# Attention by pairs of heads: when and by whom the queries' second copy is made

### What does this kernel compute?

```python
batch, n_heads, seq, head_dim = (4, 8, 576, 64)
...
scores = scale * np.matmul(q, k.transpose(0, 1, 3, 2))
thresh = np.max(scores, axis=-1, keepdims=True) - tau
scores = np.where(scores >= thresh, scores, -1000000000.0)
scores = scores - np.max(scores, axis=-1, keepdims=True)
attn = np.exp(scores)
attn = attn / (np.sum(attn, axis=-1, keepdims=True) + 1e-09)
return np.matmul(attn, v).astype(np.float32)
```

### Which lines change?

The DMA copies only the bodies (512 columns of each head) and waits for the two body activations alone, not for the tails. ScalarE writes the tails of both copies, the second copy's first. SyncE's program is put in another order: in a pair's step it sends the next pair's second copy, loads the next pair's values, loads queries and keys two pairs ahead, and stores the pair before.

```diff
--- before.py
+++ after.py
@@ -434,9 +434,9 @@
                     sp.dma_start(v_tail[rows, par, cols], pair[h, BODY:S, :]).then_inc(s_v[par], 16)
 
             def second_copy(hp, par):
-                sp.wait_ge(s_xhi, q_highs(hp + 1))
-                sp.dma_start(q1T[B_ROWS, par, 0:S].bitcast(F32), q1T[A_ROWS, par, 0:S].bitcast(F32)).then_inc(s_dup[par], 16)
-                sp.dma_start(q1T[A_ROWS, par, TAIL_B:].bitcast(F32), q1T[B_ROWS, par, TAIL_B:].bitcast(F32)).then_inc(s_dup[par], 16)
+                sp.wait_ge(s_xhi, q_highs(hp) + 2)
+                for to, of, cols in ((B_ROWS, A_ROWS, slice(0, BODY)), (A_ROWS, B_ROWS, slice(BODY_B, BODY_B + BODY))):
+                    sp.dma_start(q1T[to, par, cols].bitcast(F32), q1T[of, par, cols].bitcast(F32)).then_inc(s_dup[par], 16)
 
             def store_pair(hp, par):
                 sp.wait_ge(s_x, (hp + 1) * NU)
@@ -470,18 +470,31 @@
                                  ).then_inc(s_small, 16)
             load_expert(0, 0)
             load_expert(0, 1)
-            with sp.Fori(1, HP // 2) as g:
-                for par in range(2):
-                    hp = g * 2 + par
-                    sp.wait_ge(s_xfull, (hp - 1) * FILLS)
-                    sp.wait_ge(s_khl, hp - 1)
-                    load_heads(sp, q_h, q_raw, hp, par)
-                    load_heads(sp, k_h, k_raw, hp, par)
-                    second_copy(hp - 1, 1 - par)
-                    sp.wait_ge(s_pv, (hp - 1) * NU)
-                    load_v(hp, par)
-                    store_pair(hp - 2, par)
+            def load_qk(hp, par):
+                sp.wait_ge(s_xfull, (hp - 1) * FILLS)
+                sp.wait_ge(s_khl, hp - 1)
+                load_heads(sp, q_h, q_raw, hp, par)
+                load_heads(sp, k_h, k_raw, hp, par)
+
+            def values(hp, par):
+                sp.wait_ge(s_pv, (hp - 1) * NU)
+                load_v(hp, par)
+
+            def during(hp, par):
+                second_copy(hp + 1, 1 - par)
+                values(hp + 1, 1 - par)
+                load_qk(hp + 2, par)
+                store_pair(hp - 1, 1 - par)
+
+            load_qk(2, 0)
+            second_copy(1, 1)
+            with sp.Fori(0, (HP - 4) // 2) as g:
+                during(g * 2 + 1, 1)
+                during(g * 2 + 2, 0)
+            during(HP - 3, 1)
             second_copy(HP - 1, 1)
+            values(HP - 1, 1)
+            store_pair(HP - 3, 1)
             for half in range(2):
                 sp.wait_ge(w_sp[half], 1)
                 load_expert(1, half)
@@ -1096,6 +1109,8 @@
                 elif use == "tails":
                     for h in range(2):
                         act.copy(kT[:, par, h, BODY:S], bankx[:, TAILS[h]])
+                    for h, (rows, body, tail) in enumerate(HEADS):
+                        act.activation(q1T[HEADS[1 - h][0], par, tail], bankx[rows, TAILS[2]], ACT.Copy, scale=SCALE)
                     for rows, body, tail in HEADS:
                         act.activation(q1T[rows, par, tail], bankx[rows, TAILS[2]], ACT.Copy, scale=SCALE).then_inc(s_xhi, 1)
                 else:
```

### What does the profiler show before the change?

The page is one execution under the profiler, slowest core; times in us unless marked ns, Lnnn a source line. Parts: engine busy times, 40 slices in busy tenths (PEclk is TensorE's granted clock), DMA queues, the critical chain, the costliest instruction groups (busy, mean ns, idle before and its releaser), DMA issues.

```text
span 1166.2 us, 21515 instructions
## 1 busy us (share of the span) xinstructions
PE 1073.6 (92%) x6925; PEld 939.9 (81%) x6926; DVE 492.9 (42%) x1254; ACT 383.7 (33%) x726; POOL 474.7 (41%) x617
## 2 busy tenths in 40 slices
PE   6788888888888949999999999999999999999996
PEld 5677777777777827888888888898989989898995
DVE  7657677656766762222322323360312214031110
ACT  6556566555666631111111112330211102021110
POOL 4566557543333328588769995110101010010000
PEclk9989899888989959999999999999999999999999
DMA  7322222222222527946355545100101010010000
GB/s 220 69 52 51 51 60 68 63 62 51 51 55 62 170 66 274 319 141 228 121 193 180 189 144 171 40 15 19 37 10 46 1 38 16 18 36 9 19 1 27
DMA packets 111522, 100.36 MB, mean 86 GB/s; under 512 B 81728, under 2 KB 81728, under 8 KB 110976
## 3 DMA queue, kind: packets, MB, share of 16 engines
q1 hardware_dynamic: 98496, 71.01, 20.6%
q0 software_dynamic: 4880, 16.00, 4.4%
q10 hardware_dynamic: 8112, 12.89, 3.5%
HBM read 73.43 MB, written 22.03 MB: 82 GB/s over the span
## 4 chain that ended last, share of the span: by engine, by line
PE 73%; SPq 8%; issue 7%; DVE 5%; DMA 3%; POOL 2%; ACT 1%; DVEq 0%; POOLq 0%; ACTq 0%
PE scores L1021 6%; PE scores L1023 6%; PE scores L1022 6%; PE scores L935 4%; PE scores L937 4%; PE ptr L935 4%; PE scores L936 4%; PE ptr L937 4%; PE ptr L936 4%; SPq L420 3%; PE pvo L819 3%; PE bankx L935 3%; PE pvo L935 3%; PE bankx L937 3%; PE pvo L937 3%
## 5 line engine op out<-in xcount | busy, mean ns | idle before, releaser
L729 POOL DMA_INDIRECT out<-xm x18 | 17.7, 984 | 356.7 <-DVE xm L1570 356.7
L1244 DVE TENSOR_SCALAR_CACHE_REDUCE s_neg<-scores 128x576 f32<-128x576 f32 x144 | 108.2, 751 | 97.9 <-PE scores L786 97.0
L1217 ACT ACTIVATE hTc<-scores 128x384 fp32r<-128x384 f32 x96 | 46.9, 492 | 254.1 <-PE scores L1023 249.1
L1022 PE MATMUL scores<-xnT,w_hl 128*128 128x384 f32 x384 | 129.3, 337 | 0.0
L1023 PE MATMUL scores<-xnT,w_hl 128*128 128x384 f32 x384 | 129.3, 337 | 0.0
L1021 PE MATMUL scores<-xnT,w_hl 128*128 128x384 f32 x384 | 129.3, 337 | 0.0
L659 POOL TENSOR_TENSOR w_hl<-w_raw,w_hl 128x4096 fp32r<-128x4096 f32 x14 | 126.8, 9058 | 1.1
L1066 ACT COPY pT<-ptr 128x512 f32<-128x512 f32 (+1 forms) x144 | 92.8, 644 | 86.2 <-PE ptr L797 53.8
L1059 ACT ACTIVATE e_sb<-s_neg,negm 128x576 f32<-128x576 f32 x144 | 112.3, 780 | 4.5 <-DVE s_neg L1244 2.9
L785 PE MATMUL scores<-kT,q1T 128*128 128x288 f32 x320 | 110.0, 359 | 3.5 <-ACT q1T L1108 3.5
L1253 DVE SCALAR_TENSOR_TENSOR p_two<-s_neg,thr,e_sb 128x576 f32<-128x576 f32 x128 | 106.4, 831 | 2.9 <-ACT e_sb L1059 2.4
(11 more groups left out here) (229 smaller groups left out, 2286.0 us busy)
## 6 DMA issues: line engine op xcount, KB each, us to landing
w_raw<-in_moe_w SPq DMA_DIRECT2D x16, 2048.0 KB, 9.6
w_raw<-in_moe_w_ch SPq DMA_DIRECT2D x4, 2048.0 KB, 9.0
y_sorted<-y_sb ACTq DMA_DIRECT2D x25, 256.5 KB, 3.2
x_sorted<-ring SPq DMA_DIRECT2D x23, 256.0 KB, 5.3
xg<-x_sorted ACTq DMA_DIRECT2D x23, 256.0 KB, 5.4
q1T<-q1T SPq DMA_DIRECT2D x30, 144.0 KB, 2.4
q_raw<-in_q SPq DMA_DIRECT2D x32, 128.0 KB, 2.5
v_raw<-in_v SPq DMA_DIRECT2D x32, 128.0 KB, 2.3
```

Source lines behind the costliest of these rows:

```text
L1022: pe.matmul(o, w_hi, xnT[:, 0, c, :], start=False, stop=False)
L1244: dve.tensor_scalar(s_neg[:, i % 3, :].rearrange("p (a c) -> p a c", a=2), scores[:, (par + i) % 2, :, 0:HALF], -1.0, None, ALU.mult, ALU.min,
```

### How fast was the old version?

| | before |
|---|---|
| median of 3 runs | 1170.86 us (1170.64 to 1171.15) |
| the profiled execution's own time | 1168.11 us |
| its span | 1166.2 us |
| TensorE busy | 1073.6 us, 92% |
| VectorE busy | 492.9 us, 42% |
| ScalarE busy | 383.7 us, 33% |
| GpSimd busy | 474.7 us, 41% |
| mean granted TensorE clock | 0.963 |

### What did the forecast say?

The prediction took the order of the engines' turns to bind, not one engine's work: 3.0 us in each of 15 pairs is 45 us, plus 2 us for the clock, 47 us, giving 1124 us, range 1108 to 1141 us.

### Faster or slower?

The kernel now needs 5.1% less time.

| | before | after |
|---|---|---|
| median | 1170.79 us (4 runs) | 1110.66 us (1109.55 to 1111.31, 4 runs) |
| ratio, 95% interval | | 0.9485 (0.9469 to 0.9501) |
| profiled span | 1166.2 us | 1107.8 us |
| TensorE busy | 1073.6 us | 1049.6 us |
| mean granted clock | 0.963 | 0.985 |

The kernel became 60.1 us faster. Of the 58.4 us by which the two profiled spans differ, 24.0 us are busy time of TensorE, which executes the same 6925 matmuls in less time, and 34.4 us are time in which it stood idle.

A forecast was written before the change was run, and what follows sets the result against it.

The forecast's parts named there:

- The wait for the copy: TensorE's wait before the next pair's first score tile, for the queries' second copy, goes in 15 pairs: 3.0 us each, 45 us.
- about twenty microseconds earlier: On the DMA side, the change was to send the second copy's bodies about twenty microseconds earlier.
- Its loads of keys keep their place: GpSimd still waits for its key loads until 234.17, splits, and gives the last tile's threshold only at 236.60.
- GpSimd stands close behind: GpSimd's late threshold holds VectorE's last mask, so second-tile maxima start near 237.7 instead of 240.70: 3.0 us a pair.
- The rival named in the prediction: GpSimd's threshold and key split take up TensorE's whole wait; ScalarE's path costs 15 times 0.47 us: 1178 us; slower had chance 0.03.
- ScalarE's two additional short ends hide: ScalarE's two more short ends, 0.47 us, ahead of the two VectorE waits for, hide mostly in the wait for the threshold.
- The clock: Some of the loss from the slower clock after TensorE's stop comes back, for which 2 us were added.

### Why the prediction came true, and what it missed

**The main cause.** The gain of 60.1 us (1170.79 to 1110.66 us, ratio 0.9485, interval 0.9469 to 0.9501) comes from the order in which SyncE's one program issues its DMAs, not from dividing the copy between DMA and ScalarE. With the copy left whole, by DMA behind the tails, and only the order new (values, queries and keys, copy, store), the kernel took 1111.79 us, the same ratio. So the division isn't needed for the gain. The division alone, in the old order, wasn't run; the trace lets expect little of it, as the copy's own condition had held for 3.1 us when the copy was issued (229.38 and 232.46), behind the loads. Before, two things on the way to the next pair's tiles were late by their place alone: the second copy, which stood behind six load issues, and the keys, whose loads stood behind the store and its wait. With both put in time the two waits go together.

**The wait for the copy: right in mechanism, and in size partly by luck.** The forecast took the copy's wait away, left the keys where they were, and got 45 us (15 pairs of 3.0 us) and 2 us for the clock. With the loads put back behind the store, so that just this holds, the kernel took 1120.8 us, 50.0 us less than before. The path was right: the forecast had the second tile's maxima 5.1 us after the point where TensorE was ready for the pair's first product (232.6 to 237.7), and in that run they began 5.15 us after it (230.29 to 235.44). But two terms were off in opposite directions. There were not 15 waits to win but 13. The last pair had none before, as no loads stood ahead of its copy, and the one before the second pair stayed: 3.7 us before, 3.9 us after. That copy's DMAs stand behind the expert weights and six loads, whose issue took until 28.35 us, while its bodies were written by 17.55 us. And each pair gained more than 3.0 us: from the third pair to the fifteenth a pair took 25.2 us before (58.93 to 361.67 us in twelve pairs) and 21.7 us with the loads put back (55.41 to 315.68), which is 3.5 us. The forecast had taken its 3.0 us from one pair, in which the clock fell to 0.57; in five it fell to 0.50 and cost more. The bodies' DMAs were issued 11.9 us ahead of the pair's first product (189.79 to 201.69), not about twenty microseconds earlier than before; nothing hung on that.

**"Its loads of keys keep their place": wrong, and this is the step that failed.** The diff moves the loads of queries and keys ahead of the store. Their own conditions were long fulfilled; before, they were issued 6.8 us after the values' loads, now 2.6 us after. GpSimd, which had stood 29.9 us in 12 waits for the keys (60 to 380 us), doesn't wait for them at all now. So the last tile's threshold comes earlier: VectorE's idle time ahead of that tile's mask is 8.4 us in place of the 23.6 us with late loads, and TensorE's 5.5 us of waits for GpSimd in that run are gone. This was worth 10.1 us (1120.8 to 1110.66 us), most of the 13 us by which the time, inside the forecast range, fell below the 1124 us that were forecast. The prediction had compared the waits in the program, which are the same, and not what stands ahead of them in the queue.

**GpSimd stands close behind: right, and closer than it looked.** The forecast let GpSimd's late threshold bound the gain. With the kernel before changed only so that the copy is issued ahead of the loads, the time was 1171.76 us (ratio 1.0014, interval 0.9997 to 1.003). TensorE's 41.2 us of waits for the copy were replaced by 40.0 us of waits for GpSimd, whose keys' loads now stood behind the copy's own wait for the tails. The rival named in the prediction, a wait that only changes its name, is thus real, and what kept the change from it is that no copy that waits for the tails stands ahead of the loads.

**ScalarE's two additional short ends hide: right as far as seen.** VectorE waits longer for the queries' tails (11.8 us in 13 times, before 3.7 us in 12), but the kernel without the two additional writes took 1111.79 us against 1110.66 us. The two kernels differ also in how the copy is made, so this shows no cost of the writes, and doesn't measure it. That they hide in the wait for the threshold, as was forecast, isn't shown.

**The clock: right in direction, and a larger part of the gain than the 2 us suggest.** The forecast added 2 us for the clock; its 3.0 us a pair already held what the clock cost up to the second tile. Before, TensorE stopped for 2.7 to 3.7 us in 14 pairs. In the 4 us behind the stop the granted clock was 0.50 to 0.65 in 11 of them, and 1.00 in three (the stops that ended at 110.54, 185.55 and 311.79), though these were as long as the others (2.80, 2.88 and 2.76 us). After, with no such stop, it was 1.00 in the stretch of 60 to 330 us, where it had been 0.93. The Trainium skill, "TensorE: Matmul & The Clock Gate", Part 1, says that an idle array falls from 2.4 to 1.2 GHz; the trace agrees in 11 of the 14 stops and not in three. The 4 us behind three stops of the kernel before, with the levels 1.00, 0.50 (the 1.2 GHz level throughout) and 0.57 (columns: stretch, length, busy time of the five engines, clock, DMA share, GB/s):

```profile
110.54:114.54 4.00, 4.00 (x42) 3.66 (x42) 2.20 (x7) 1.53 (x3) 2.87 (x8) 1.00 0.00 0
...
134.19:138.19 4.00, 4.00 (x24) 3.65 (x26) 1.80 (x6) 0.59 (x1) 1.98 (x6) 0.50 0.00 0
...
235.50:239.50 4.00, 3.99 (x28) 3.64 (x30) 1.80 (x6) 0.59 (x1) 2.24 (x6) 0.57 0.00 0
```

The pairs of one kernel thus show what the clock cost. From one pair's first product to the next took 23.6 us on average where the clock held behind the stop, 25.0 us where it was 0.57, and 26.4 us where it was 0.50; after the change it took 20.9 us. By this estimate about 21 of the 60.1 us came with the clock (five pairs of 1.5 us, five of 2.8 us), and TensorE's 24.0 us less of busy time fits it.

The 60 to 330 us of the kernel before and, below it, of the changed kernel:

```profile
60.00:330.00 270.00, 233.76 (x2241) 206.72 (x2241) 185.81 (x552) 168.94 (x336) 141.61 (x339) 0.93 0.25 57
```

```profile
60.00:330.00 270.00, 257.78 (x2670) 228.24 (x2669) 227.40 (x663) 208.97 (x429) 174.10 (x393) 1.00 0.32 77
```

In the same 270 us TensorE executes 2670 matmuls instead of 2241, in 97 ns of busy time each against 104 ns. No run changed the clock alone, so the 21 us stay an estimate.

### What carries over to other kernels?

Where one engine issues several kinds of DMA in program order, each waits for all that stands ahead of it, their waits included: for each, compare the time of its issue with the time when its own condition was fulfilled, and put those first whose condition is old and whose reader is near the critical path. Do this before anything is split or given to another engine; here the order alone gave the whole gain. Look also for a case that doesn't wait: in the kernel before, the last pair, with no loads ahead of its copy, pointed at the cause. Count the waits that can go, and don't take one pair for all when the clock differs between them. And move both of two waits that lie within a few microseconds of each other, or the second takes the place of the first, as it did here (41.2 us became 40.0 us).

### What of the hardware was not expected

- A DMA whose condition isn't fulfilled holds back those behind it on the queue: SyncE issued nothing from 224.04 to 225.97, where it waited for the store's condition, and the loads, free since about 203, were issued only at 228.56, behind that store. The Trainium skill, "DMA: Bandwidth & Descriptors", in the section "Anatomy of one DMA — SWDGE (gpsimd) path", says that a wait on a semaphore takes place on the issuing sequencer, before dispatch; the trace of the SyncE queue, another path, agrees with this standstill. Without any wait, one issue took 0.5 to 0.7 us here, and the copy behind the six loads was issued 3.1 us after its condition held.
- The clock fell behind most stops of TensorE, not behind all: of stops of 2.76 to 2.88 us, three were followed by 4 us at 1.00 and others by 4 us at 0.50 or 0.57.
- GpSimd's second step of the key split (128x640, two inputs) took 2.0 us on average in the changed kernel, 1.54 us before, and VectorE's masks 0.88 us against 0.83 us (60 to 330 us). Before, VectorE stood idle during the split; now it masks a tile meanwhile, and one such mask took 1.35 us. With the loads late the split took 1.58 us again, and with the whole copy in the new order 1.82 us. The Trainium skill, "GPSIMD Engine Reference", section "Specifications", names the SBUF interfaces as shared with VectorE; the two durations agree with that, though no run here tried it alone, and what it costs the kernel isn't measured. The split in the kernel before and in the changed kernel (count, busy us, mean ns, idle us before):

```profile
L614 POOL TENSOR_TENSOR k_hl<-k_raw,k_hl 128x640 fp32r<-128x640 f32 x11 | 17.0, 1542 | 0.9
```

```profile
L627 POOL TENSOR_TENSOR k_hl<-k_raw,k_hl 128x640 fp32r<-128x640 f32 x12 | 24.1, 2005 | 1.0
```
